# The first batch's second softmax in token halves, and a new order of its attention stage

## The diff under test

For batch 0 the second softmax is done in four units: both groups for tokens 0 to 287 (units 0 and 1), then both for tokens 288 to 575 (units 2 and 3). Units 0 and 1 stay ahead of the first chunk; of units 2 and 3 only the transpose out of PSUM does, and the rest goes into chunks 2 to 15 of tile 0. Tile 0 waits for `a2_lo` of units 0 and 1, tile 1 for that of 2 and 3. Later batches keep one unit per group, with numbers shifted by two. In batch 0 TensorE transposes group 0's weights ahead of group 1's scores and computes `scores_q(0)` ahead of `packed_rows(1)`; ScalarE, not VectorE, copies the transposed weights of batch 0 out of PSUM; the first `packed_w` has PSUM of its own (`pw_first`, in banks of `y_ps`); q of group 0 is loaded ahead of v of group 1; `invert_sum1` is what stood in `drain_a1T` behind the copy.

```diff
             at_first = ctx.enter_context(nc.psum_tensor("at_first", [P, 1024], F32))
+            pw_first = ctx.enter_context(nc.psum_tensor("pw_first", [P, 1024], F32))
...
+        def pw_at(b, n):
+
+            return pw_first if b == 0 and n == 0 else at_ps
...
+        def unit(u):
+            return (u % NR, u // NR) if u < 2 * NR else (u - NR, None)
+
+        def unit_blocks(u):
+            half = unit(u)[1]
+            return slice(0, NB) if half is None else slice(half * NB // 2, (half + 1) * NB // 2)
+
+        def unit_tokens(u):
+            half = unit(u)[1]
+            return slice(0, S) if half is None else slice(half * HT, (half + 1) * HT)
...
             load_kp(0, 1)
+            load_q(0, 0)
             load_v(0, 1)
-            load_q(0, 0)
             load_q(0, 1)
...
                 if n == 0:
                     pe.wait_ge(packedT_ready, NR * (b + 1))
-                    pe.wait_ge(t2_ready, NR * (b + 1))
+                    if b >= 1:
+                        pe.wait_ge(t2_ready, NR * (b + 1) + 2)
+                elif m == 1:
+                    pe.wait_ge(t2_ready, NR + 1)
...
-                        last = nc.tensor.matmul(at_ps[rows, r * FW:(r + 1) * FW], packedT[dims, r, rows],
+                        last = nc.tensor.matmul(pw_at(b, n)[rows, r * FW:(r + 1) * FW], packedT[dims, r, rows],
...
             def attention_first():
                 pe.wait_ge(ident_ready, 1)
                 scores_p(0)
+                tr_a1(0)
                 scores_p(1)
-                tr_a1(0)
                 packed_rows(0)
                 tr_a1(1)
                 tr_packed(0)
+                scores_q(0)
                 packed_rows(1)
-                scores_q(0)
                 tr_packed(1)
                 scores_q(1)
...
-                if T % 2 == 0 and c == 0:
-                    pe.wait_ge(a2_lo_ready, NR * (b + 1))
+                if T < 2 and c == 0:
+                    pe.wait_ge(a2_lo_ready, NR * (T + 1))
+                elif T % 2 == 0 and c == 0:
+                    pe.wait_ge(a2_lo_ready, NR * (b + 2))
...
                 if T == 0 and c == 0:
-                    pe.wait_ge(t2_ready, NR)
+                    pe.wait_ge(t2_ready, 2 * NR)
...
+            def drain_a1T(G):
+
+                act.wait_ge(a1T_ps_done, G + 1)
+                if G >= 1:
+                    act.wait_ge(packed_ps_done, G)
+                nc.scalar.copy(a1T[:, :, :].rearrange("p (a j) n -> p a (j n)", a=2),
+                               halves(at(G))[0:KEYS, :, 0:3 * P]).then_inc(a1T_ready, 1)
+
+            def exp2(u):
+                part = t2[:, unit(u)[0] % NR, unit_blocks(u), :]
+                act.wait_ge(sub2_ready, u + 1)
+                nc.scalar.activation(part, part, ACT.Exp, scale=SCALE).then_inc(exp2_ready, 1)
+
+            def round_a2(u):
+                b, r, tokens = unit(u)[0] // NR, unit(u)[0] % NR, unit_tokens(u)
+                act.wait_ge(a2_ready, u + 1)
+                nc.scalar.copy(a2_hi[b % 2][:, r, tokens], a2[:, r, tokens]).then_inc(a2_hi_ready, 1)
...
-                        exp1(NR + (c - 7) // 4)
+                    elif c == 7:
+                        exp1(NR)
+                        exp2(2)
+                        exp2(3)
+                    elif c == 11:
+                        exp1(NR + 1)
+                    if c == 12 or c == 13:
+                        round_a2(c - 10)
...
             exp1(0)
+            drain_a1T(0)
             exp1(1)
+            drain_a1T(1)
             exp2(0)
+            round_a2(0)
             exp2(1)
-            round_a2(0)
+            round_pw(0, 0)
             round_a2(1)
-            round_pw(0, 0)
             for T in range(NT1):
                 for c in range(FC):
...
+            def invert_sum1(G):
                 r = G % NR
-                dve.wait_ge(a1T_ps_done, G + 1)
...
+            def transpose_s2(u):
+                G, half = unit(u)
...
+                if half is None:
+                    nc.vector.transpose(t2_part(u).rearrange("p (a t) n -> p a (t n)", a=2), halves(at(G))[:, :, 0:HT]
+                                        ).then_inc(t2_ready, 1)
+                else:
+                    nc.vector.transpose(t2_part(u).rearrange("p t n -> p (t n)"), halves(at(G))[:, half, 0:HT]
+                                        ).then_inc(t2_ready, 1)
...
+            def find_max2(u):
+                dve.wait_ge(t2_ready, u + 1)
+                nc.vector.reduce_max(stat_part(max2, u), t2_part(u), AX_X).then_inc(max2_ready, 1)
+
+            def subtract2(u):
+                dve.wait_ge(max2_ready, u + 1)
+                nc.vector.tensor_tensor(t2_part(u), t2_part(u), over_block(max2, u), ALU.subtract).then_inc(sub2_ready, 1)
+
+            def find_sum2(u):
+                dve.wait_ge(exp2_ready, u + 1)
+                nc.vector.reduce_sum(stat_part(sum2, u), t2_part(u), AX_X).then_inc(sum2_ready, 1)
+
+            def normalise2(u):
+                dve.wait_ge(sum2_ready, u + 1)
+                nc.vector.tensor_scalar(stat_part(max2, u), stat_part(sum2, u), EPS, None, ALU.add).then_inc(sume2_ready, 1)
+                dve.wait_ge(sume2_ready, u + 1)
+                nc.vector.reciprocal(stat_part(sum2, u), stat_part(max2, u)).then_inc(rinv2_ready, 1)
+                dve.wait_ge(rinv2_ready, u + 1)
+                nc.vector.tensor_tensor(t2_part(u), t2_part(u), over_block(sum2, u), ALU.mult).then_inc(a2n_ready, 1)
+
+            def transpose_a2(u):
+                dve.wait_ge(a2n_ready, u + 1)
+                nc.vector.transpose(a2[:, unit(u)[0] % NR, unit_tokens(u)], t2_part(u).rearrange("p t n -> p (t n)")
+                                    ).then_inc(a2_ready, 1)
+
+            def lo_a2(u):
+                b, r, tokens = unit(u)[0] // NR, unit(u)[0] % NR, unit_tokens(u)
+                dve.wait_ge(a2_hi_ready, u + 1)
+                nc.vector.tensor_tensor(a2_lo[b % 2][:, r, tokens], a2[:, r, tokens],
+                                        a2_hi[b % 2][:, r, tokens].bitcast(F32), ALU.subtract).then_inc(a2_lo_ready, 1)
...
+                    elif c == 2 or c == 4:
+                        find_max2(c // 2 + 1)
+                        subtract2(c // 2 + 1)
+                    elif c == 7:
+                        find_max1(G)
+                    elif c == 8:
+                        find_sum2(2)
+                        normalise2(2)
+                    elif c == 9:
+                        invert_sum1(G)
+                        drain_a1T(G)
+                    elif c == 10:
+                        drain_packed(G)
+                        drain_packedT(G)
+                        find_sum2(3)
+                    elif c == 11:
+                        find_max1(G + 1)
+                        normalise2(3)
+                    elif c == 12:
+                        transpose_a2(2)
+                        transpose_a2(3)
+                    elif c == 13:
+                        invert_sum1(G + 1)
+                        drain_a1T(G + 1)
+                    elif c == 14:
+                        drain_packed(G + 1)
+                        drain_packedT(G + 1)
+                        lo_a2(2)
+                    elif c == 15:
+                        lo_a2(3)
...
             find_max1(0)
+            invert_sum1(0)
             find_max1(1)
-            drain_a1T(0)
             drain_packed(0)
-            drain_a1T(1)
             drain_packedT(0)
-            drain_packed(1)
-            drain_packedT(1)
+            invert_sum1(1)
             transpose_s2(0)
             find_max2(0)
             subtract2(0)
+            drain_packed(1)
+            drain_packedT(1)
+            find_sum2(0)
+            normalise2(0)
             transpose_s2(1)
             find_max2(1)
             subtract2(1)
-            find_sum2(0)
-            normalise2(0)
             transpose_a2(0)
+            lo_a2(0)
             find_sum2(1)
             normalise2(1)
             transpose_a2(1)
-            lo_a2(0)
-            lo_a2(1)
             lo_pw(0, 0, 0)
             lo_pw(0, 0, 1)
+            lo_a2(1)
+            transpose_s2(2)
+            transpose_s2(3)
             for T in range(NT1):
                 for c in range(FC):
```

More of the change, by code:

```diff
@@ L368, in scores_q @@
                     if b >= 1:
-                        pe.wait_ge(t2_ready, G)
+                        pe.wait_ge(t2_ready, G + 2)
                 for h in range(QH):
@@ L572, in round_pw @@
                     act.wait_ge(pw_done, NR * (b * NF + n) + r + 1)
-                    nc.scalar.copy(up_hi[n // 2][:, n % 2 * NR + r, :], at_ps[:, r * FW:(r + 1) * FW]).then_inc(pw_hi_ready, 1)
+                    nc.scalar.copy(up_hi[n // 2][:, n % 2 * NR + r, :], pw_at(b, n)[:, r * FW:(r + 1) * FW]).then_inc(pw_hi_ready, 1)
             def round_w1_out(i):
@@ L582, in round_w2 @@
                     act.wait_ge(pw_lo_ready, B * NF * NR)
-                    act.wait_ge(a2_lo_ready, NG)
```

(72 more changed lines are left out.)

## The program it belongs to

```python
def _attn_ref(q, k, v, p):          # q, k, v: (8, 8, 576, 64); p: (8, 8, 32, 64)
    scale = 1.0 / np.sqrt(q.shape[-1])
    def sm_attn(qq, kk, vv):
        s = scale * np.matmul(qq, kk.transpose(0, 1, 3, 2))
        s = s - np.max(s, axis=-1, keepdims=True)
        a = np.exp(s)
        a = a / (np.sum(a, axis=-1, keepdims=True) + 1e-09)
        return np.matmul(a, vv)
    p_packed = sm_attn(p, k, v)
    return sm_attn(q, p_packed, p_packed)

def reference(...):
    x = attn_out.transpose(0, 2, 1, 3).reshape(4608, 512)
    h = x @ w_in                                   # 512 x 2048
    h = h * np.tanh(softplus(h))                   # Mish
    x = h @ w_out                                  # 2048 x 512
    h = x @ w2_in
    return ((h - np.tanh(h)) @ w2_out).astype(np.float32)
```

## Where the time went without the edit

| | before |
|---|---|
| device time, median of 3 runs | 1521.33 us (1521.03 to 1521.7) |
| device time of the profiled execution | 1520.89 us |
| its span | 1519.1 us |
| TensorE matmul (PE) busy | 1492.7 us, 98% |
| VectorE (DVE) busy | 519.1 us, 34% |
| ScalarE (ACT) busy | 557.4 us, 37% |
| chain that ended last | PE 97%, DVE 1%, ACT 1% |
| PE busy in 0 to 5, 5 to 10, 10 to 15, 15 to 20 us | 0.00, 1.82, 3.86, 4.07 us |
| PE busy in 20 to 25, 25 to 30, 30 to 35, 35 to 40 us | 2.77, 0.74, 1.50, 5.00 us |
| PE busy in 50 to 60, 60 to 70, 70 to 80, 80 to 100 us | 10.00, 8.52, 8.51, 20.00 us |

### Profiler output for the unedited kernel

The page is one execution under the profiler, slowest core; times in us unless marked ns, Lnnn a source line. Parts: engine busy times, 40 slices in busy tenths (PEclk is TensorE's granted clock), DMA queues, the critical chain, the costliest instruction groups (busy, mean ns, idle before and its releaser), DMA issues.

```text
span 1519.1 us, 23383 instructions
## 1 busy us (share of the span) xinstructions
PE 1492.7 (98%) x9968; PEld 1297.5 (85%) x9968; DVE 519.1 (34%) x924; ACT 557.4 (37%) x1097; POOL 47.5 (3%) x42
## 2 busy tenths in 40 slices
PE   4999999999999999999999999999999999999999
PEld 2899999898999989899888888888888888888887
DVE  5543343534334343444422222222222222222222
ACT  2645454555545455555322222222222222222222
POOL 0000000000000000000110010101000010101000
PEclk9999999999999999999999999999999999999999
DMA  6843232333323330234201000010101000010000
GB/s 221 278 141 116 97 117 81 101 109 103 122 91 117 96 110 19 72 112 140 75 1 56 1 29 28 3 54 1 56 0 56 0 28 29 1 56 1 28 0 28
DMA packets 57528, 105.31 MB, mean 69 GB/s; under 512 B 3664, under 2 KB 18000, under 8 KB 57424
## 3 DMA queue, kind: packets, MB, share of 16 engines
q1 hardware_dynamic: 57424, 103.82, 20.8%
HBM read 84.93 MB, written 18.87 MB: 68 GB/s over the span
## 4 chain that ended last, share of the span: by engine, by line
PE 97%; DVE 1%; ACT 1%; DMA 0%; issue 0%; SPq 0%; ACTq 0%
PE y_ps L479 9%; PE y_ps L478 9%; PE y_ps L477 9%; PE h_ps L498 9%; PE h_ps L500 9%; PE y_ps L514 9%; PE y_ps L512 9%; PE h_ps L499 9%; PE y_ps L513 9%; PE h_ps L460 5%; PE h_ps L462 4%; PE h_ps L461 4%; PE at_ps L391 2%; PE at_ps L352 1%; PE at_ps L374 1%; PE at_ps L342 1%
## 5 line engine op out<-in xcount | busy, mean ns | idle before, releaser
L612 ACT ACTIVATE t_h<-h_ps 128x512 f32<-128x512 f32 x144 | 86.1, 598 | 599.6 <-PE h_ps L500 599.6
L477 PE MATMUL y_ps<-g_hi,w_out_hi 128*128 128x288 f32 x1024 | 301.6, 295 | 0.0
L479 PE MATMUL y_ps<-g_hi,w_out_lo 128*128 128x288 f32 x1024 | 301.3, 294 | 0.0
L478 PE MATMUL y_ps<-g_lo,w_out_hi 128*128 128x288 f32 x1024 | 300.9, 294 | 0.0
L788 DVE TENSOR_TENSOR g_lo<-g_all,g_hi 128x512 fp32r<-128x512 f32 x144 | 99.8, 693 | 557.1 <-ACT g_hi L617 557.1
L779 DVE TENSOR_TENSOR g_lo<-g_all,g_hi 128x288 fp32r<-128x288 f32 x256 | 117.7, 460 | 348.6 <-ACT g_hi L608 347.5
L498 PE MATMUL h_ps<-up_hi,w_in_hi 128*128 128x512 f32 x576 | 224.1, 389 | 0.0
L500 PE MATMUL h_ps<-up_hi,w_in_lo 128*128 128x512 f32 x576 | 224.1, 389 | 0.0
L499 PE MATMUL h_ps<-up_lo,w_in_hi 128*128 128x512 f32 x576 | 224.1, 389 | 0.0
L512 PE MATMUL y_ps<-w_out_hi,g_hi 128*128 128x512 f32 x576 | 224.1, 389 | 0.0
L513 PE MATMUL y_ps<-w_out_hi,g_lo 128*128 128x512 f32 x576 | 224.1, 389 | 0.0
(11 more groups left out here) (79 smaller groups left out, 1525.2 us busy)
## 6 DMA issues: line engine op xcount, KB each, us to landing
w_in_raw<-in_moe_w_in SPq DMA_DIRECT2D x32, 1024.0 KB, 5.0
kT<-in_k SPq DMA_DIRECT2D x16, 576.0 KB, 4.1
v_nat<-in_v SPq DMA_DIRECT2D x16, 576.0 KB, 4.5
qT<-in_q SPq DMA_DIRECT2D x16, 576.0 KB, 4.1
x_layer<-y_sb SPq DMA_DIRECT2D x64, 144.0 KB, 1.9
up_lo<-x_layer SPq DMA_DIRECT2D x9, 1024.0 KB, 5.0
out_y<-y_sb SPq DMA_DIRECT2D x36, 256.0 KB, 2.3
w_raw<-in_moe_w_out SPq DMA_DIRECT2D x16, 512.0 KB, 3.7
```

The source lines that it names most:

```text
L477: nc.tensor.matmul(y_ps[j][:, 0:HT], w_out_hi[:, c, js], gh, start=c == 0, stop=False)
L478: nc.tensor.matmul(y_ps[j][:, 0:HT], w_out_hi[:, c, js], gl, start=False, stop=False)
L479: last = nc.tensor.matmul(y_ps[j][:, 0:HT], w_out_lo[:, c, js], gh, start=False, stop=c == FC - 1)
```

## Expected

TensorE was taken to bound the kernel, busy 98% of the span, so only its idle time could move: 1521.3 - 6.9 (earlier start) + 1.0 (half exponents in tile 0) = 1515.4 us; predicted 1515.5 us, range 1514.0 to 1518.0.

## On the chip

Change in run time: -0.22%.

| | before | after |
|---|---|---|
| device time, median | 1521.43 us (14 runs, 1519.94 to 1522.0) | 1518.07 us (14 runs, 1516.48 to 1518.64) |
| ratio to before | | 0.9978, 95% interval 0.9971 to 0.9985 |
| profiled execution: time / span | 1520.89 / 1519.1 us | 1517.92 / 1516.1 us |
| TensorE busy | 1492.7 us | 1494.4 us |
| TensorE idle in 50 to 60, 60 to 70, 70 to 80 us | 0.00, 1.48, 1.49 us | 2.41, 0.00, 1.75 us |

What follows compares the result with a forecast made beforehand.

Steps and rivals of the forecast that it cites:

- TensorE's matmuls stay as they are, so only its idle time can move, and the change acts on the start: Whole span: TensorE busy 98%, holding 97% of the chain of waits; 7.75 us idle before the first up-projection.
- First up-projection near 26.6 us, 6.9 us earlier: Start: was 33.49 us; order saves about 4 us, halves some 5 us, less about 2.1 us of new waits.
- The times along the new order: Start: second scores near 15.3 us, not 18.72; VectorE's transpose of them near 16.5, not 20.59; about 4 us gained.
- the price of a half operation: Before the first up-projection: fourteen wide VectorE operations at about 0.4 us each for 0.76, some 5 us less.
- all new waits: Start: about 2.1 us lost as ScalarE and TensorE hand over more often and pieces are shorter than a hand-over chain.
- The returned half fits into VectorE's gaps: First tile: VectorE's 3.87 us wait around ScalarE's table switch swallows most of the other half's work.
- The two half exponents in ScalarE's queue cost 1.0 us in all: First tile: 0.4 us each beside the table switch and the full exponent of 0.68 us, where TensorE already waits; 1.0 us charged.
- The later batches were taken as unchanged: After the first tile: no term in the sum, which holds only 6.9 us gained and 1.0 us charged.

Runs made afterwards that it cites:

- run 288: Not a run label: "profiled run" followed by "288-column matmuls"; that run is the changed kernel's profiled execution, 1517.92 us against 1520.89 us before.

## Afterwards

### Why the prediction was wrong, point by point

The change made the kernel 3.36 us faster (1521.43 to 1518.07 us); 1515.5 us had been forecast, a gain of 5.9 us. **The main cause of the gain is the earlier first up-projection, at 27.09 us instead of 33.49 us: 6.40 us, on a kernel that TensorE bounds from there to the end. About half of it was given back: some 2.2 us in tile 0 (4.17 us of lead left at its first store), and 1.2 us in the even tiles after it (2.97 us left at tile 15). The prediction had priced neither the 1.2 us nor the 1.5 us that TensorE's half clock cost in tile 0.** A stall is here TensorE's wait for VectorE's copy of the transposed weights; tile 0 has two, 1.48 us each in the kernel before.

- *TensorE's matmuls stay as they are, so only its idle time can move, and the change acts on the start.* That TensorE bounds the span is right: the 2.97 us of lead left at tile 15 are the 3.0 us by which the span shrank (1519.1 to 1516.1 us). "Only its idle time can move" is wrong: TensorE ran the same 9968 matmuls and was busy 1.7 us longer.
- *First up-projection near 26.6 us, 6.9 us earlier.* Nearly right: 27.09 us. The times along the new order were right within 0.3 us up to the transpose of the second scores, and of the miss 0.32 us is only that TensorE's first matmul began at 5.37 us in this execution and at 5.05 us in the one before. The term that was mis-sized is the price of a half operation, 0.4 us by the prediction and 0.46 us in the trace, so fourteen of them save 4.2 us and not 5. With the new order and whole groups the up-projection starts at 31.16 us: the order gives 2.33 us and the halves give 4.07 us. The order had moved the transpose by 4.1 us, and new waits and drains in VectorE's chain took 1.8 us of that, against 2.1 us forecast for all new waits.
- *The returned half fits into VectorE's gaps.* Right: where VectorE had waited 3.87 us at chunk 8 it still waited 2.02 and 1.12 us around the new work, and with the half exponents left out and the two small operations of the last point put back, the stalls were 1.48 us each again and the kernel took 1514.13 us.
- *The two half exponents in ScalarE's queue cost 1.0 us in all.* The first stall grew by 0.93 us, which looks like the forecast by luck: 0.26 us of it came from the small operations of the last point, and the exponents made 0.66 us (0.68 us when two such exponents were added to the kernel before). Wrong is what follows: the prediction took a stall to cost its length. Behind a longer stall TensorE's clock fell to 1.2 GHz in part of the runs. In the profiled run 288-column matmuls took 0.24 us instead of 0.13 us each on the chain for some 3.4 us, and the lead fell by 1.52 us beyond the stall's own 0.93 us. In three other profiles with such a stretch in tile 0 the same working gives 1.5 to 1.6 us. Between runs the difference is smaller: with the exponents added to the kernel before, the runs with the lower mean clock took 1.0 us more than the others, and 0.7 us more with the small operations moved there; what offsets the rest is not shown, but the time at the slow pace behind the start also differs from run to run.
- *Do longer stalls bring the stretch?* On the start of the kernel before it is shown: its own 36 runs, with stalls of 1.48 us, never read a mean clock of 0.999 (two read 0.996, which could hide a stretch), and 10 of 22 did once stalls were lengthened to 1.76 or 2.16 us. On the changed start, units in halves, 11 of 24 runs with stalls of 1.75 us or more read it and 0 of 5 with stalls of 1.48 us, which fits but is few. How the odds go with the length isn't settled. Nor was it tested whether the time of the stall after the clock's rise counts beside its length.
- *The later batches were taken as unchanged.* This is the step that failed outright. The prediction looked at batch 0 only, and the diff reordered two small operations of every batch: the add and the reciprocal of `invert_sum1` (0.15 and 0.17 us) went from behind VectorE's copy to ahead of it, and TensorE's `packed_rows` waits for that copy. Each of the 12 places in tiles 2 to 12 lost 0.1 us, 1.2 us in all, and each stall in tile 0 got 0.26 to 0.28 us longer. With the two operations put back behind the copy, and nothing else, the changed kernel took 1516.45 us and lost 0.14 instead of 1.20 us behind tile 0; put ahead of it in the kernel before, they alone made that one 2.0 us slower (1523.38 us).

The sum after the fact, in the profiled run: 6.40 us of earlier start, 0.48 us saved between the up-projections of chunks 0 and 3 by a shorter time at the slow pace, less 0.93 and 0.26 us of longer stalls, 1.52 us of half clock and 1.20 us in the even tiles, is 2.97 us, against a span 3.0 us shorter.

### What to carry to other kernels

Where one engine bounds the kernel and waits for copies by another, an operation that nobody waits for goes behind the copy, in every iteration: 0.3 us of it ahead cost 0.1 us twelve times over, as much as a third of the gain, and the view of waits showed nothing. When a diff rewrites a prologue, read which of its helpers the steady loop calls too. A stall of TensorE must be priced with the clock behind it, and the lead between two traces, taken at a common event of each tile, finds small repeated losses that a view of waits leaves out.

### What the runs showed of the hardware that was not expected

The half-clock stretch is not a fixed property of a kernel: with two exponents added to the kernel before (a stall of 2.16 us), six runs of the same program had a mean clock of 0.999 and five had 1.000.

The clock also differs from run to run inside the start. The profiled run of the changed kernel with the half exponents left out and the two small operations put back had its second set of transposes at the pace of 2.4 GHz, while the changed kernel's profile has the same ones at that of 1.2 GHz; each from its own timeline:

```profile
13.06 0.86 PE L360 MATMUL at_first<-ident,a 128*96 128x128 f32 x6 [0.54 <-ACT a L581]
```

```profile
13.18 1.51 PE L360 MATMUL at_first<-ident,a 128*96 128x128 f32 x6 [0.54 <-ACT a L581]
```

Its first up-projection started at 25.30 us, 1.8 us before that of the changed kernel's profile. Of these 1.8 us only 0.45 us was left at the up-projection of chunk 5 (40.28 us against 40.73): the half clock lasted longer behind the start, and TensorE waited 0.61 us for a load of `w_in_raw`, which it does not in the changed kernel's profile. The clock was then down again at the up-projection (granted 0.50 from 24 to 28 us), after TensorE had stood idle for 5.8 us, and two of the five runs, with a mean clock of 0.998, were about 1 us below the other three. The same may stand behind the four shortest of the changed kernel's 14 runs (1516.48 to 1517.05 us, mean clock 0.996), but no profile of one was taken, and three more with 0.996 took 1517.95 to 1518.09 us. The granted clock reads 1.00 at the first up-projection of the changed kernel, where the matmuls ran at 0.24 us each; before the first recorded change of it the pace of the matmuls is the surer sign.
